# A fused attention and two-layer MLP kernel: down-projection pieces are loaded earlier in the queue, and the first span's norm is spread over attention pairs

**Profiler page.** One profiled execution on the slowest core, in us unless ns is written; L12 is line 12 of the kernel. 1 busy time (PEld: TensorE's weight loads), 2 busy tenths in 40 slices (PEclk: granted clock), 3 DMA queues, 4 the chain that ended last, 5 costly groups with the idle time before them and its releaser, 6 DMA issues.

```text
span 1063.7 us, 16295 instructions
## 1 busy us (share of the span) xinstructions
PE 998.8 (94%) x5904; PEld 907.7 (85%) x5904; DVE 637.5 (60%) x1258; ACT 452.8 (43%) x970; POOL 310.9 (29%) x246
## 2 busy tenths in 40 slices
PE   5999998898899599999799798899999999999998
PEld 4777776697899599999799798898989989898996
DVE  5777777576557649778577078470584507563351
ACT  4777767533335223434233233351452515333250
POOL 2646733411401156324324233302020110301012
PEclk9999999998899899999899899899999999999999
DMA  7475544256713648465665656541625444182412
GB/s 231 149 229 179 162 155 124 71 217 258 251 63 142 237 189 323 159 283 185 229 264 192 246 217 228 213 182 50 230 107 220 177 177 170 40 308 98 168 31 89
DMA packets 58591, 192.58 MB, mean 181 GB/s; under 512 B 8272, under 2 KB 19024, under 8 KB 52368
## 3 DMA queue, kind: packets, MB, share of 16 engines
q1 hardware_dynamic: 58512, 191.54, 49.9%
HBM read 150.02 MB, written 41.49 MB: 180 GB/s over the span
## 4 chain that ended last, share of the span: by engine, by line
PE 78%; DMA 9%; DVE 5%; ACT 3%; issue 2%; SPq 2%; POOL 2%; DVEq 0%; ACTq 0%; POOLq 0%
PE banks L1613 15%; PE banks L1614 15%; PE banks L1615 15%; PE banks L1746 6%; PE banks L1745 6%; PE banks L1744 6%; DMA stage_d<-w 5%; PE banks L1527 4%; PE banks L1559 4%; PE banks L1498 3%; DMA kept<-ws 3%; DMA wu<-kept 1%; PE banks L1501 1%; DVE ws L1209 1%; PE banks L1537 1%
## 5 line engine op out<-in xcount | busy, mean ns | idle before, releaser
L1613 PE MATMUL banks<-xb,wu 128*128 128x384 f32 x864 | 289.2, 335 | 3.1 <-POOL xb L762 1.8
L1615 PE MATMUL banks<-xb,wu 128*128 128x384 f32 x864 | 288.7, 334 | 0.0
L1614 PE MATMUL banks<-xb,wu 128*128 128x384 f32 x864 | 288.7, 334 | 0.0
L732 POOL TENSOR_TENSOR wd<-stage_d,wd 128x512 fp32r<-128x512 f32 x84 | 115.6, 1383 | 526.7 <-ACT wd L907 526.7
L1613 PEld LDWEIGHTS banks<-xb,wu 128*128 128x128 f32 x864 | 162.2, 188 | 4.3 <-POOL xb L762 2.1
L1614 PEld LDWEIGHTS banks<-xb,wu 128*128 128x128 f32 x864 | 162.2, 188 | 0.2
L1615 PEld LDWEIGHTS banks<-xb,wu 128*128 128x128 f32 x864 | 162.2, 188 | 0.0
L1613 PE MATMUL banks<-hid_main,wd 128*128 128x384 f32 x288 | 103.3, 359 | 41.0 <-POOL wd L732 36.0
L907 ACT ACTIVATE wd<-stage_d 128x512 fp32r<-128x512 f32 x84 | 51.5, 629 | 176.5 <-PE banks L1746 96.5
L962 ACT ACTIVATE scratch<-scratch 128x384 f32<-128x384 f32 x144 | 75.3, 523 | 114.0 <-DVE scratch L1309 52.1
L971 ACT ACTIVATE hid_main<-scratch 128x384 fp32r<-128x384 f32 x144 | 72.2, 517 | 119.0 <-DVE scratch L1351 119.0
(11 more groups left out here) (165 smaller groups left out, 1699.5 us busy)
## 6 DMA issues: line engine op xcount, KB each, us to landing
wu<-kept SPq DMA_DIRECT2D x48, 1792.0 KB, 10.4
stage_d<-w SPq DMA_DIRECT2D x84, 256.0 KB, 2.8
kept<-ws SPq DMA_DIRECT2D x20, 1024.0 KB, 5.3
qk_raw<-qk_t SPq DMA_DIRECT2D x16, 576.0 KB, 3.4
cum_b<-cum_dram SPq DMA_DIRECT2D x32, 288.0 KB, 5.6
kept<-wu SPq DMA_DIRECT2D x12, 768.0 KB, 4.1
kept<-ws SPq DMA_DIRECT2D x8, 768.0 KB, 4.4
v_sb<-v_p SPq DMA_DIRECT2D x16, 320.0 KB, 4.4
```

Of the source, the lines that this page charges most:

```text
L732: nc.gpsimd.tensor_tensor(wd[:, d % 2, 1, :], stage_d[:, d % 2, :], f32(wd[:, d % 2, 0, :]), ALU.subtract).then_inc(wd_split, 1)
L1613: nc.tensor.matmul(dst, w_hi_part, m_hi, start=start, stop=False)
L1614: nc.tensor.matmul(dst, w_hi_part, m_lo, start=False, stop=False)
L1615: return nc.tensor.matmul(dst, w_lo_part, m_hi, start=False, stop=stop)
```

**Starting point.**

| what | before |
|---|---|
| time, median of 3 runs | 1065.71 us (1062.2 to 1067.31) |
| time of the profiled execution | 1065.55 us |
| span of the profiled execution | 1063.7 us |
| mean granted TensorE clock | 0.976 of full speed |
| TensorE matmul (PE) busy | 998.8 us (94%) |
| VectorE (DVE) busy | 637.5 us (60%) |
| ScalarE (ACT) busy | 452.8 us (43%) |
| GpSimd (POOL) busy | 310.9 us (29%) |
| loads of split weights `wu<-kept` | 48 of 1792.0 KB, median 10.4 us to landing |
| loads of down pieces `stage_d<-w` | 84 of 256.0 KB, median 2.8 us to landing |
| stores of sums `kept<-ws` | 20 of 1024.0 KB, 8 of 768.0 KB, medians 5.3 and 4.4 us |

**Computes.**

```python
def _attn_ref(q, k, v, f):                      # (4, 8, 576, 64), causal, with a decay
    log_f = np.log(np.clip(f, 0.0001, 1.0)); cum = np.cumsum(log_f, axis=-1)
    scores = q @ k.T / sqrt(D) + cum[:, :, :, None] - cum[:, :, None, :]   # masked above the diagonal
    return softmax(scores) @ v
def _moe_ref(x, w_gate, w_val, w_out, rms_g):   # x 2304x512, d_ff 1536
    xn = x / sqrt(mean(x * x) + 1e-6) * rms_g
    g = xn @ w_gate
    return (g * sigmoid(g) * (xn @ w_val)) @ w_out
def _moe2_ref(x, w_in, w_out):                  # d_ff 2048
    h = x @ w_in
    return (h * sigmoid(h)) @ w_out
x = attention output, as 2304 tokens x 512;  out = _moe2_ref(_moe_ref(x))
```

**Patch.** In the sync program, down pieces 2 and 3 of a half are issued in its last up cycle, ahead of the stores of that cycle's sums and of the next cycle's split weights; the weights of the next half's first cycle come in the last cycle, and those of its second cycle behind all down pieces, before the job's store. In the last plain cycle of a half, ScalarE and VectorE do the later unit's sums after the last gate. In attention, the squares begin at pair 3 instead of 5, the means are taken at pairs 8 and 10 instead of 11 and 12, the start value's Ln and Exp stand apart in pair 11 instead of together in pair 13, two of ScalarE's copies of that time go to VectorE, the Newton step is three instructions instead of four and is done by tile of 384 tokens, as is the norm; the second tile is normed around the last pair.

```diff
+
+GUESS_PAIR = 11
+BY_DVE = frozenset(((GUESS_PAIR, 1), (GUESS_PAIR - 1, "r0")))
...
+def by_scalar(turn):
+    return AT_TURN[turn][1] in BY_ACT and AT_TURN[turn] not in BY_DVE
+
+
 def copies(turn, by_act):
 
-    return sum((AT_TURN[t][1] in BY_ACT) == by_act for t in range(turn + 1))
+    return sum(by_scalar(t) == by_act for t in range(turn + 1))
...
-SQUARES_PAIR, SUMS_PAIR, MEAN_PAIR = 5, 10, 11
+SQUARES_PAIR, SUMS_PAIRS, MEAN_PAIRS = (3, 6), (7, 9), (8, 10)
 PREP_PAIR = 1
...
             for g in range(NHALF):
+                final = CYCLES_OF[g][-1]
                 load_down(g, 0)
                 load_down(g, 1)
                 for n in CYCLES_OF[g]:
                     for q in RAW_IN_CYCLE.get(n, ()):
                         keep_raw(q)
+                    if n == final:
+                        load_down(g, 2)
+                        load_down(g, 3)
                     for q in SUMS_IN_CYCLE.get(n, ()):
                         keep_and_load(q)
-                    if n + 1 < NCYC and n + 1 >= PLAIN and n != CYCLES_OF[g][-1]:
+                    if PLAIN <= n + 1 < NCYC and n != CYCLES_OF[g][0]:
                         load_up(n + 1)
                     job(("cycle", n))
-                if g == 1:
-                    load_unit(UNITS1)
-                if CYCLES_OF[g][-1] + 1 < NCYC and CYCLES_OF[g][-1] + 1 >= PLAIN:
-                    load_up(CYCLES_OF[g][-1] + 1)
-                load_down(g, 2)
-                load_down(g, 3)
                 if g == 0:
                     for q in RAW_IN_DOWN:
                         keep_raw(q)
@@ -636,8 +651,12 @@
                     load_down(g, 5)
                     keep_and_load(SUMS_IN_DOWN[1])
                 else:
+                    if g == 1:
+                        load_unit(UNITS1)
                     for c in range(4, CHUNKS_OF[g]):
                         load_down(g, c)
+                if PLAIN <= final + 2 < NCYC:
+                    load_up(final + 2)
                 job(("down", g))
                 if g >= HALVES1 and g % 2 == 1:
                     for j in range(NROW):
...
-                if SQUARES_PAIR <= p < SQUARES_PAIR + DC:
-                    pool.wait_ge(x_done, HEADS)
-                    square_sums(0, p - SQUARES_PAIR, slice(0, SEQ))
-                if p == SQUARES_PAIR + DC:
-                    pool.wait_ge(x_done, 2 * HEADS - 1)
-                    for c in range(DC):
-                        square_sums(0, c, slice(SEQ, SPAN))
-                if p == SUMS_PAIR:
-                    first_sums()
+                if 0 <= p - SQUARES_PAIR[0] < DC:
+                    c = p - SQUARES_PAIR[0]
+                    pool.wait_ge(x_done, 2 * (c + 1))
+                    square_sums(0, c, slice(0, SEQ))
+                if 0 <= p - SQUARES_PAIR[1] < DC:
+                    c = p - SQUARES_PAIR[1]
+                    pool.wait_ge(x_done, 2 * (DC + c) + 1)
+                    square_sums(0, c, slice(SEQ, SPAN))
+                if p in SUMS_PAIRS:
+                    first_sums(SUMS_PAIRS.index(p))
...
+            def guess_log(span):
+
+                act.wait_ge(mean_out, 2 * span + 2)
+                nc.scalar.activation(norm_tmp(span, 1), norm_tmp(span, 0), ACT.Ln).then_inc(ln_done, 1)
+
+            def guess_exp(span):
+
+                act.wait_ge(ln_done, span + 1)
+                nc.scalar.activation(norm_tmp(span, 1), norm_tmp(span, 1), ACT.Exp, scale=-0.5).then_inc(guess_done, 1)
+
             def guess(span):
-
-                act.wait_ge(mean_out, 2 * span + 2)
-                a, b = (norm_tmp(span, i) for i in range(2))
-                nc.scalar.activation(b, a, ACT.Ln).then_inc(ln_done, 1)
-                act.wait_ge(ln_done, span + 1)
-                nc.scalar.activation(b, b, ACT.Exp, scale=-0.5).then_inc(guess_done, 1)
+                guess_log(span)
...
                 here, following = p < NPAIRS, p + 1 < NPAIRS
-                if p == MEAN_PAIR + 2:
-                    guess(0)
+                if p == GUESS_PAIR:
+                    guess_log(0)
                 if p == PREP_PAIR:
                     w_raw(0)
                 if p == PREP_PAIR + 1:
@@ -919,10 +946,11 @@
                 if p == NPAIRS - 1:
                     xb_high(0, "B11")
                 if here:
-                    take_out(p, 1)
+                    if p != GUESS_PAIR:
+                        take_out(p, 1)
                     exps(p, 3)
                     exps(p, 4)
-                if p > 0:
+                if p > 0 and p != GUESS_PAIR:
...
                     exps(p + 1, 1)
                 if p == NPAIRS - 1:
                     xb_high(0, "B21")
+                if here:
+                    take_out(p, "t0")
+                if p == GUESS_PAIR:
+                    guess_exp(0)
+                if following:
+                    exps(p + 1, 2)
+                if p == NPAIRS:
                     xb_high(0, "B12")
                     xb_high(0, "B22")
-                if here:
-                    take_out(p, "t0")
-                if following:
-                    exps(p + 1, 2)
...
                 silu(n, 3, 0)
-                for q in sums[1:]:
-                    w_sums(q)
+                if not last:
+                    for q in sums[1:]:
+                        w_sums(q)
                 hid_high(n, 3, 0)
                 silu(n, 1, 0)
                 if n == MEAN_CYCLE[1]:
                     w_sums(sums[0])
                 hid_high(n, 1, 0)
+                if last:
+                    for q in sums[1:]:
+                        w_sums(q)
...
-            def newton_step(span, k):
-
-                if k == 0:
+            def newton_step(span, k, t=None):
+
+                at = newton_before(span) + (k if t is None else 2 * k + t)
+                if k > 0:
+                    dve.wait_ge(newton, at if t is None else at - 1)
+                else:
                     dve.wait_ge(guess_done, span + 1)
                     if span == 1:
                         dve.wait_ge(sums_split, 8)
                     elif span > 1:
                         dve.wait_ge(hid_split, through(CYCLES_OF[2 * span - 2][-1]))
-                else:
-                    dve.wait_ge(newton, 4 * span + k)
-                a, b, c = (norm_tmp(span, i) for i in range(3))
+                cols = slice(0, SPAN) if t is None else slice(t * TT, (t + 1) * TT)
+                a, b, c = (norm_tmp(span, i)[:, cols] for i in range(3))
                 if k == 0:
-                    step = nc.vector.tensor_tensor(c, b, b, ALU.mult)
+                    step = nc.vector.scalar_tensor_tensor(out=c, in0=b, scalar=-0.5, in1=b, op0=ALU.mult, op1=ALU.mult)
                 elif k == 1:
                     step = nc.vector.tensor_tensor(c, c, a, ALU.mult)
-                elif k == 2:
-                    step = nc.vector.tensor_scalar(c, c, -0.5, 1.5, ALU.mult, ALU.add)
                 else:
-                    step = nc.vector.tensor_tensor(b, b, c, ALU.mult)
+                    step = nc.vector.scalar_tensor_tensor(out=b, in0=c, scalar=1.5, in1=b, op0=ALU.add, op1=ALU.mult)
                 step.then_inc(newton, 1)
 
-            def normalise_x(span, c):
-
-                dve.wait_ge(newton, 4 * span + 4)
-                x = x_sb[:, c, span * SPAN:(span + 1) * SPAN]
-                nc.vector.scalar_tensor_tensor(out=x, in0=x, scalar=gain_sb[:, c:c + 1], in1=norm_tmp(span, 1),
+            def normalise_x(span, c, t=None):
+
+                dve.wait_ge(newton, newton_before(span) + (3 if t is None else 5 + t))
+                cols = slice(0, SPAN) if t is None else slice(t * TT, (t + 1) * TT)
+                x = x_sb[:, c, span * SPAN + cols.start:span * SPAN + cols.stop]
+                nc.vector.scalar_tensor_tensor(out=x, in0=x, scalar=gain_sb[:, c:c + 1], in1=norm_tmp(span, 1)[:, cols],
                                                op0=ALU.mult, op1=ALU.mult).then_inc(x_normed, 1)
...
                 if p > 1:
                     x_out(p - 2, 1)
+                if p == GUESS_PAIR + 2:
+                    newton_step(0, 1, 0)
+                if p == GUESS_PAIR + 3:
+                    newton_step(0, 2, 1)
+                if p == GUESS_PAIR + 4:
+                    normalise_x(0, 2, 0)
                 if p > 0:
                     take_out(p - 1, "t1")
                 if here:
                     shift(p, 4)
-                if p in (MEAN_PAIR, MEAN_PAIR + 1):
-                    t = p - MEAN_PAIR
+                if p in MEAN_PAIRS:
+                    t = MEAN_PAIRS.index(p)
                     dve.wait_ge(mean_done, t + 1)
                     nc.vector.tensor_scalar(norm_tmp(0, 0)[:, t * TT:(t + 1) * TT].rearrange("p (a n) -> p a n", a=2),
                                             first_mean_view, RMS_EPS, None, ALU.add).then_inc(mean_out, 1)
@@ -1246,22 +1288,31 @@
                     invert(p - 1)
                 if following:
```

(107 more changed lines are left out.)

**Effect.** The edit saved 2.9% of the run time.

| | before | after |
|---|---|---|
| time, median | 1065.03 us (4 runs, 1062.2 to 1067.31) | 1033.2 us (4 runs, 1032.13 to 1035.66) |
| ratio, 95% interval | 1 | 0.9706 [0.9676, 0.9735] |
| profiled execution, its time and its span | 1065.55, 1063.7 us | 1032.13, 1030.3 us |
| mean granted TensorE clock | 0.976 | 0.992 |
| TensorE matmul busy | 998.8 us (94%) | 989.9 us (96%) |

The account below looks back on a forecast made before the run. TensorE was taken to bound the kernel, losing time to waits in the down-projections after attention. Terms of -26, -9, -2 and -3 us made -40 together, so 1026 us, range 1012 to 1042.

Parts of the forecast that it names:

- main step: Down-projections: pieces 2 and 3 issued ahead of the split weights have their splits ready when TensorE arrives; -26 us in Strassen halves.
- The Strassen halves: Their down-projections: 20.2 us of TensorE's waits for GpSimd's part of a piece vanish, with some 6 us of clock: -26 us.
- The second half: At 345 to 375, 11.2 us idle and 2.2 lost to the clock; 4 us of wait kept: -9 us.
- The first half: Gate wait of 3.7 us goes, but later stores of sums hold up pieces 3 and 5: -2 us only.
- Attention: At 160 to 180, 3.7 us idle around the norm's start value; spread over pairs, most comes back: -3 us.
- The other side: SyncE stalls, weights some 4 us late in twelve halves, longer last pairs: 1075 us; chance of slower 0.04.

**Why the prediction was right in its main step and missed in the second half.**

The kernel was forecast at 1026 us, 40 us faster, and took 1033.2, 31.8 faster; the range of 1012 to 1042 held it. In what follows the kernel's twelve halves each have an up stage (the up-projection) and a down stage (the down-projection, from its first matmul), and stage lengths are from the traces. By them the four terms came to 23.2, 2.8, 1.0 and 5.5 us where 26, 9, 2 and 3 were forecast: attention, sized too small, made up for part of the miss in the second half, and that was luck.

**Main cause.** Down pieces 2 and 3 no longer stand in the transfer queue right behind two 1.8 MB loads of split weights. With that move alone the kernel took 1033.57 us against 1065.21, as much as the whole change gives. Before, the load of such a piece in the fourth half took 13.06 us from its issue to its landing, and TensorE waited 7.65 us for what is made from it:

```profile
514.50 0.69 PE L1613 MATMUL banks<-hid_main,wd 128*128 128x384 f32 x1 [7.65 <-POOL wd L732]
```

**The Strassen halves: -26 forecast, -23 measured.** The forecast was that all waits for pieces behind the split weights vanish there. Right in mechanism and nearly in size. Waits of 20.2 us in halves 4 to 6 shrank to 2.9 (1.43 and 1.42 are left), and the rest, 6 us, came from the clock: in the window of the old wait it was 0.90, in the fourth and fifth half's down stages now 1.00. The remaining 1.4 us each are, by the trace, GpSimd's own: in the fourth half it splits a unit's sums (L726, 3.07 us) right before piece 4, as its lines of the timeline after the change show, and TensorE waits until 507.8. No run moved that work.

```profile
502.71 3.07 POOL L726 TENSOR_TENSOR ws<-stage_u,ws 128x1024 fp32r<-128x1024 f32 x1 [0.87 <-ACT ws L917]
505.74 3.95 POOL L751 TENSOR_TENSOR wd<-stage_d,wd 128x512 fp32r<-128x512 f32 x2
```

The prediction's picture, pieces ahead of the weights, was not the only way there, though. The change issues the weights also ahead of a store for which SyncE waits in the last cycle. With only the pieces put back, behind weights and store, these halves kept all of their gain: in the fourth the weights went out 10.7 us ahead of the pieces, where it had been 1.6 us. Either move suffices there, so their effects don't add.

**The second half: -9 forecast, -2.8 measured.** This is the step that failed: "piece 4 now queues behind the same weights and a store of sums: I keep 4 us of wait". The queue was seen rightly, but the waits were 7.3 and 1.0 us, at a clock of 0.91; the load of piece 4 took 12.89 us, with two loads of weights, a store and a unit's load issued in the 4.5 us ahead of it. What was left out is the change's third part, the sums moved behind the last gates. It was booked only as the end of a gate wait (TensorE waiting for VectorE's product with the gate) in the first half. In the second it delays the last store of sums, and the weights stand behind that store in SyncE's program, so they go out only 3.9 us ahead of piece 4, and 7.5 us with the sums' order put back. With the sums' order put back alone the down stage took 29.2 us instead of 35.7; with only the weights' places put back, 36.8; with only the pieces moved, in the kernel before, 29.8. With weights and unit issued behind pieces 4 and 5 it took 26.4 us and the kernel 1026.82, and of the 7.3 and 1.0 us of waits only 1.0 was left: the long wait was this queue too.

**The first half: -2 forecast, -2.1 measured for its down stage, +1.1 for its up stage.** The chain of waits goes through the stores of sums, which share one buffer, as forecast; no run broke that chain. The store that was to start some 2 us later, behind the piece loads, left 3.6 us after the down stage's start, where before it left with it. The gate waits went from 3.7 to 0.8 us, and the piece waits from 5.9 to 8.4. Here, behind earlier pieces, the sums' later place does help: without it the stage took 37.2 us instead of 34.9, with gate waits of 7.0 us over the half. Over both plain halves' down stages it costs 6.5 and gives 2.3 us.

**Attention: -3 forecast; the norm alone measured -4.5 (2.8 to 6.2).** The 3.7 us of idle time around the norm's start value went, and the clock there rose from 0.91 to 1.00. A wait of 2.9 us came in its place ahead of the first up stage: TensorE waits for VectorE's last write of the attention output, which now stands behind 2.68 us of norming the second tile. That cost was expected in kind. The term was too small by 1.5 us, and the interval still holds it, barely.

**The other side** was a kernel of 1075 us: SyncE stalled on the earlier piece loads, late weights in each half, and longer last pairs. SyncE did stall in the first half, by the 3.6 us above. No up stage from the second half on grew, and attention became shorter.

Moving the pieces alone (ratio 0.9706) and changing the norm alone (0.9958) multiply to 0.9665, about 1029.4 us. The kernel with these two and the earlier weights, but the sums where they had been, came to 0.9680, or 1030.9 us on the same base. The whole change, at 1033.2, is 2 to 4 us above these, within the intervals of the ratios. The stage lengths say 4.2: the later sums cost about what the norm gave.

**What to carry to other kernels.**

When an engine waits for a small transfer, look at what was issued ahead of it on the same queue, in bytes and in time since; moving either the small one forward or the large one far enough ahead cured it in three of this kernel's halves, and doing both paid once. Before a step of work is moved later to end one wait, follow the stores that hang on it, and what the queue's program holds behind these. In these three halves a wait taken away from the matmul engine gave back the idle time and about a third more by the clock, so price both.

**What the runs showed of the hardware.**

What was issued just ahead of a small transfer set its time to landing: 256 KB landed in 2.8 us at the median, and in 12.89 us when 3.7 MB of weights, a store of 1 MB and half a MB of a unit had been issued in the 4.5 us before, with the queue moving 361 GB/s over 346 to 365. The granted clock was 0.84 to 0.91 over the down stages of the second and the fourth to sixth half that held a wait of 6 us or more, 0.87 over the first half's after the change, where the longest was 3.25 us behind one of 3.88, and 1.00 over the fourth half's, where TensorE had waited 1.43 us. The split of 128x1024 sums took GpSimd 2.78 us and VectorE 1.22, each on the average after the change (3.07 and 1.24 in the lines read above).
